# First tile of a pooled attention with two feed-forward layers: the weight splits placed behind the chunk's other operations on VectorE and ScalarE

### Which function is being tuned?

```python
k_p = k.reshape(B, H, Sp, 8, D).mean(axis=3)          # B 8, H 8, S 576, Sp 72, D 64
v_p = v.reshape(B, H, Sp, 8, D).mean(axis=3)
scores = matmul(q, k_p.T) / sqrt(D)
attn = exp(scores - max(scores)); attn = attn / (sum(attn) + 1e-9)
x = matmul(attn, v_p)                                  # as 4608 tokens x 512
h = x @ w_in1;  x = (h - tanh(h)) @ w_out1             # 512 -> 2048 -> 512
h = x @ w_in2;  out = (h * cos(h)) @ w_out2
```

### What was edited?

In the first tile each engine gets its part of the split of chunk c+4 at the end of step c and not ahead of the operations of chunk c+2: on ScalarE `w_hi` stands behind the activations and, in every third step, behind the exponentials; on VectorE `w_lo` stands behind the chunk's operations. The load of chunk c+5 and its wait keep their place on ScalarE. The numbers of instructions and what they compute are the same.

```diff
@@ ScalarE, body @@
                     if first and 0 < c and c + AHEAD + 1 < CH:
                         load_w(act, 0, c + AHEAD + 1)
-                    if first and c + AHEAD < CH:
-                        w_hi(0, c + AHEAD)
                     if swap and 0 < c < CH - 1:
...
                     if attend and c < 3 * UNITS and c % 3 == 0:
                         exps(m, 0, u == UNITS - 1)
+                    if first and c + AHEAD < CH:
+                        w_hi(0, c + AHEAD)
                 drain_y(t)
@@ VectorE, body @@
                     if attend and c % 3 == 1:
                         normalise(m, 0, c // 3 == UNITS - 1)
-                    if first and c + AHEAD == CH // 2:
-                        dve.wait_ge(vx_ready, 1)
-                    if first and c + AHEAD < CH:
-                        w_lo(0, c + AHEAD)
                     if swap and 0 < c < CH - 1:
                         w_lo(1, c - 1)
...
                     elif c + 2 == CH:
                         g_lo_part(CH * (t + 1) - 1, (CH - 1) % 2)
+                    if first and c + AHEAD == CH // 2:
+                        dve.wait_ge(vx_ready, 1)
+                    if first and c + AHEAD < CH:
+                        w_lo(0, c + AHEAD)
```

### Where does the old version spend its time?

How to read it: one execution, slowest core, us unless ns; L and a number is a source line. 1 busy time by engine, 2 the same in 40 slices (tenths; PEclk the granted TensorE clock), 3 DMA queues, 4 the chain that set the end, 5 groups by cost and what they waited for, 6 DMA issues and landing times.

```text
span 1695.1 us, 26199 instructions
## 1 busy us (share of the span) xinstructions
PE 1678.9 (99%) x9149; PEld 1368.1 (81%) x9149; DVE 1156.2 (68%) x1963; ACT 870.9 (51%) x1985; POOL 118.1 (7%) x151
## 2 busy tenths in 40 slices
PE   7999999999999999999999999999999999999999
PEld 6778777777877777788888888888888888888887
DVE  6987666666766666565778666667666766676665
ACT  6776566666666566654665343434343434333333
POOL 4312112020110200000000000000000000000000
PEclk9999999999999999999999999999999999999999
DMA  7632132131313211120333010101010100001000
GB/s 209 171 110 88 35 99 67 46 107 40 101 34 97 67 46 44 38 72 1 104 96 100 0 51 0 50 0 50 0 50 0 38 11 23 26 3 47 0 26 25
DMA packets 91864, 91.99 MB, mean 54 GB/s; under 512 B 9888, under 2 KB 61088, under 8 KB 91808
## 3 DMA queue, kind: packets, MB, share of 16 engines
q1 hardware_dynamic: 85088, 86.01, 16.7%
q10 hardware_dynamic: 6720, 5.24, 1.0%
HBM read 63.96 MB, written 27.26 MB: 54 GB/s over the span
## 4 chain that ended last, share of the span: by engine, by line
PE 97%; DVE 2%; DMA 0%; ACT 0%; issue 0%; SPq 0%; ACTq 0%
PE y_ps L605 46%; PE h_ps L590 46%; PE unit_ps L699 2%; PE unit_ps L663 1%; PE unit_ps L654 1%; DMA temps<-q_t 0%; PE unit_ps L683 0%; PE unit_ps L648 0%; DVE temps L997 0%; DVE w_los L973 0%; DVE g_lo L984 0%; PE h_ps L726 0%; DVE temps L1004 0%; DVE temps L994 0%; DVE small L1039 0%
## 5 line engine op out<-in xcount | busy, mean ns | idle before, releaser
L590 PE MATMUL h_ps<-x_hi,w_his 128*128 128x512 f32 x1152 | 454.7, 395 | 1.5 <-DVE x_lo L1073 1.0
L590 PE MATMUL h_ps<-x_hi,w_los 128*128 128x512 f32 x1152 | 448.9, 390 | 0.0
L590 PE MATMUL h_ps<-x_lo,w_his 128*128 128x512 f32 x1152 | 448.8, 390 | 0.0
L590 PEld LDWEIGHTS h_ps<-x_hi,w_his 128*128 128x128 f32 x1152 | 216.3, 188 | 51.4 <-issue 6.7
L590 PEld LDWEIGHTS h_ps<-x_hi,w_los 128*128 128x128 f32 x1152 | 216.1, 188 | 46.2
L590 PEld LDWEIGHTS h_ps<-x_lo,w_his 128*128 128x128 f32 x1152 | 216.4, 188 | 43.3
L821 ACT ACTIVATE temps<-temps 128x512 f32<-128x512 f32 x144 | 91.2, 633 | 285.0 <-DVE temps L1022 285.0
L994 DVE TENSOR_TENSOR temps<-temps,h_ps 128x512 f32<-128x512 f32 x144 | 98.9, 687 | 199.4 <-ACT temps L807 199.3
L984 DVE TENSOR_TENSOR g_lo<-temps,g_hi 128x512 fp32r<-128x512 f32 x288 | 203.6, 707 | 21.8 <-ACT g_hi L791 16.9
L799 ACT ACTIVATE temps<-h_ps 128x512 f32<-128x512 f32 x144 | 86.1, 598 | 232.7 <-PE h_ps L590 224.2
L1012 DVE TENSOR_SCALAR temps<-temps 128x512 f32<-128x512 f32 x144 | 61.4, 427 | 199.4 <-ACT temps L817 199.3
(11 more groups left out here) (144 smaller groups left out, 2075.9 us busy)
## 6 DMA issues: line engine op xcount, KB each, us to landing
arena<-q_t SPq DMA_DIRECT2D x38, 256.0 KB, 3.5
y_t<-y_stage SPq DMA_DIRECT2D x36, 256.0 KB, 2.2
x_raw<-y_t SPq DMA_DIRECT2D x36, 256.0 KB, 3.6
out<-y_stage SPq DMA_DIRECT2D x36, 256.0 KB, 2.2
x_raw<-x_t SPq DMA_DIRECT2D x32, 256.0 KB, 3.5
arena<-k_t SPq DMA_DIRECT2D x14, 576.0 KB, 4.1
arena<-v SPq DMA_DIRECT2D x28, 256.0 KB, 3.8
arena<-w_in SPq DMA_DIRECT2D x16, 256.0 KB, 2.8
```

Source lines behind the costliest of these rows:

```text
L590: last = pe.matmul(h_ps[:, c % 2, :], w[:, c, k, :], x[:, k, :], start=(k == 0 and i == 0), stop=(k == KB - 1 and i == 2))
```

### How fast was the old version?

| | before |
|---|---|
| time, median of 3 runs | 1697.14 us (1697.11 to 1697.48) |
| the profiled execution | 1696.78 us, span 1695.1 us |
| PE (TensorE matmul) busy | 1678.9 us, 99% |
| DVE (VectorE) busy | 1156.2 us, 68% |
| ACT (ScalarE) busy | 870.9 us, 51% |
| POOL (GpSimd) busy | 118.1 us, 7% |
| DVE busy from 50 to 100 us | 45.5 of 50 us |
| granted TensorE clock | 0.999 |

### What did the forecast say?

TensorE, busy 99% of the span, was taken to set the end. Nothing won back, some 14 us lost in ten first-tile chunks, part hidden by a 2 to 3 us lead: +12 us on 1697, so 1709 us, range 1702 to 1715.

### What happened to the run time?

Run time went up by 1.1%.

| | before | after |
|---|---|---|
| time, median | 1697.12 us (1695.21 to 1697.48) | 1713.7 us (1711.72 to 1716.66) |
| ratio | | 1.0106, 95% interval 1.0093 to 1.0118 |
| profiled execution, its span | 1696.78 us, 1695.1 us | 1711.72 us, 1710.0 us |
| granted TensorE clock, mean | 0.999 | 0.997 |
| PE busy, 40 to 140 us | 98.04 of 100 us | 88.34 of 100 us |

The change makes the kernel 1.06% slower: about 18 us by the ratio (16 to 20), 16.6 us by the medians. Added to the 1697.1 us that the forecast started from, the ratio gives 1715.1 us, against a forecast of 1709 and a range up to 1715. All of it arises in the first tile: from 140 us on PE is busy for 99.8% of the time in both.

The account below looks back on a forecast made before the run.

Parts of the forecast that it names:

- The loop becomes 7.2 to 7.5 us a chunk: First tile, chunks 1 to 10: activations 2.1 us, load issue 0.6 to 0.9, VectorE's chunk 3.3, split 1.2, in turn.
- Ten chunks lose some 14 us: First tile: three chunks take 23 us against 18 to 20 for TensorE, so ten chunks lose some 14 us.
- The 2 to 3 us by which results lead TensorE hide part: First tile: results come 2 to 3 us ahead of TensorE, hiding part of the 14 us; sum +12 us.
- Could win back at most the 1.26 us, I count 0: First transposes' softmax wait: g_lo 1.2 us earlier could win at most 1.26 us; normalisation keeps its place, so 0.
- The later tiles stay as they are: Tiles after the first: they have no such load, so they stay unchanged, and TensorE cannot catch up.
- The rival, a lead large enough to hide the loop (1697 us): First tile: VectorE's results lead TensorE enough to swallow the longer loop, 1697 us; within 0.2% given 0.09.

Follow-up runs that it names:

- the kernel with three fills: Changed kernel plus 16, 32 and 20 unused transposes of a constant in TensorE's normalisation waits in steps 1, 4 and 10: 1712.05 us, ratio 1.0091.
- both kernels with fills: Changed kernel plus unused constant transposes in TensorE's waits: steps 1, 4, 10 (1712.05 us, ratio 1.0091), or steps 1, 4, 7, 10 (1713.63 us, ratio 1.0097).

### Why was the prediction right in direction and short in size?

**Main cause, shown.** In steps 1 to 10 of the first tile ScalarE issues a load ahead of its activations and waits there for VectorE's split of an earlier chunk. With that split moved to the end of VectorE's step the two engines work in turns, 7.6 us a chunk and 8.3 us with exponentials, where TensorE needs 6.0 to 6.9. TensorE falls 13.3 us behind by the last transposes of the tile. With the load alone moved behind the activations, and both splits still late, the kernel took 1698.49 us, 1.0011 of the time before, against 1.0106.

Why it costs so much: the activations also need a result of VectorE's, the rest part g_lo of an earlier chunk's hidden values, but that had ended at 63.35 us, and they began at 66.19. VectorE's copy and split behind g_lo and the issue of the load stand between. So by an estimate from these times the loop would take 4.8 us a chunk without the held load, less than TensorE's 6.0. The wait (1.8 us) and the issue (1.05 us) were moved together; no run parts them, but by the same estimate an issue that isn't held gives 5.8 us, which TensorE's pace still hides.

**"The loop becomes 7.2 to 7.5 us a chunk": right to 0.1 us.** From one load's issue to the next it is 7.62 us (57.53 to 65.15): issue 1.05 us, to VectorE's first operation 2.16, its chunk 3.17, split and handing over 1.24. The issue was taken as 0.6 to 0.9 us. The chunk with exponentials takes 8.33 us (65.15 to 73.48), and three take 23.5 us (57.53 to 81.07); 23 was forecast.

**"Ten chunks lose some 14 us": right.** Between the first and the last transposes the changed kernel takes 69.97 us in one execution and 71.46 in another, against 56.36 before: 13.6 and 15.1 us lost in nine chunks.

**"The 2 to 3 us by which results lead TensorE hide part": the step that failed.** This took some 2 us off the 14. Such a lead exists for the hidden values: in the kernel before, g_hi ends at 52.76 us and TensorE uses it at 55.91. What TensorE waits for first in the changed kernel is the normalisation, and where the tile begins it had no lead: the kernel before waits 1.26 us for it at the first transposes, reaches the second 0.19 us after it has ended (70.26 and 70.45), and waits 0.43 us at the third. The longer loop was therefore charged in full: three turns of three chunks at 23.5 us are 14.1 us more than TensorE's 56.4, and 13.6 and 15.1 were measured. In the first execution 6.6 us of the 13.6 are waits for the normalisation between the first and the last transposes (0.4 before), 1.4 waits for g_hi and 1.1 for splits; 2.5 are matmuls at half clock behind the wait of 4.14 us, which ran where TensorE would otherwise have waited, and the rest is in no listed wait. A lead must be taken at the wait that ends last, and there it was zero.

**The slow clock: left out, 1.7 us by the trace.** Behind the last of these waits (2.47 us) the granted clock was 0.64 in one window of 2 us and 0.50, the 1.2 GHz level, in the next, and the step to the next `output` took 4.97 us and not 3.30: 1.7 us. The later tiles lag by it too, in both profiled executions. It is the second term that the sum lacked. The Trainium skill (TensorE: Matmul & The Clock Gate, "What's actually happening") says that the clock goes with how busy the array was of late, and that only the levels 1.2 and 2.4 GHz exist; the two levels agree with the windows here. Without the deduction and with this term, 14 + 1.7 gives 1713 us; the median of the first four executions was 1713.7, and the ratio gives 1715. The 2 us between lie within what the executions differ by.

**"Could win back at most the 1.26 us, I count 0": right.** At the same place the changed kernel waits 2.18 and 2.89 us in its two profiled executions, and the transposes come at 52.22 and 53.73 against 52.57.

**"The later tiles stay as they are": right.** The last transposes' lag of 13.3 us, with the 1.7 us behind them, is to 0.1 us the 14.9 us by which the whole span grew. In the second execution 1.2 us stand ahead of the first transposes, 15.1 between first and last, 1.7 behind: to 0.1 us the 17.9 us of its span's excess.

**The rival, a lead large enough to hide the loop (1697 us), fell**: at the first three of the tile's four transposes the normalisation led by 0.2 us at most.

**Open.** The nine executions of the changed kernel go from 1710.4 to 1716.7 us. The six with a mean granted clock of 0.994 or 0.995 took 1714.1 to 1716.7, the three with 0.996 or 0.997 took 1710.4 to 1711.9. Yet with added transposes in all four of TensorE's waits for the normalisation the mean clock was 0.998 or 0.999 and the time still 1711.6 to 1714.4, so the clock isn't shown to be the reason. There the loop was longer, and 3.2 of its 3.5 us more are VectorE's splits that took up to 2.41 us instead of 1.21 beside GpSimd's additions; of the 1.5 us between the two profiled executions of the changed kernel 1.2 are such a split. A longer loop makes TensorE wait more, which may in turn lower the clock. The 1.7 us of slow clock thus stay a reading of the trace, not a difference between two runs. The 0.11% that remains with the load moved wasn't followed further.

### What carries over to other kernels?

Before an operation is moved back, ask which semaphore it raises and which in-order queue stands at a wait for it ahead of other work: here a load four chunks ahead of its use, in no hurry, held the activations. Write the loop as a sum, with one engine's part behind the other's, and compare it with the pace of the bound engine; whatever is above is charged in full if at the wait that ends last there is no lead. A load and its wait belong behind the operations that don't need it.

### What did the runs show of the hardware?

- TensorE's granted clock fell to 0.50 in or behind waits of 4.14, 2.89 and 2.47 us, but not behind one of 2.18 us; in the kernel with three fills it fell behind one of 2.12 us (0.50 from 104 to 106 us). A wait of 1.79 us for the same split ended in both kernels with fills: with four of them the clock was 0.55 in the next 2 us (68 to 70), with three it stayed 1.00 (70 to 72). A wait's length alone didn't decide it.
- VectorE's subtraction of 128x1024 took 1.21 us alone and 2.38 us when it started 0.11 us after one of GpSimd's additions of 128x576 (58.26 and 58.15). In the same execution another started 0.01 us ahead of such an addition (67.04 and 67.05): then it took 1.21 us, and the addition 2.47 us and not 1.41. In these two the one that came second paid. The Trainium skill (GPSIMD Engine Reference, "Specifications") says that GpSimd's SBUF interfaces are shared with VectorE, with contention for VectorE instructions with two SBUF inputs; this is such an instruction, and the trace agrees, at up to twice the time.
